# Storing slot rows in pieces of 32, reordering the last two columns, and moving one weighing to ScalarE

## The diff under test

Three edits. The slots' rows of a tile, four groups of 32 rows at four places of the output, were stored by one transfer with a three-dimensional address; now each group is a transfer of its own, and each of the two queues issues two groups of either tile. In the last block the order on TensorE ends hidden 14, hidden 15, result 13, result 14, result 15 instead of hidden 14, result 13, hidden 15, result 14, result 15, and VectorE interleaves the gates of columns 14 and 15. The first tile of the second block is weighed by ScalarE after the gate of column 2, not by VectorE.

```diff
-        def store_slots(engine, a):
-            engine.dma_start(out.rearrange("(b r) d -> b r d", r=S + NS)[a * (P // NS):(a + 1) * (P // NS), S:S + NS, :],
-                             orow[a][:, :]).then_inc(slots_stored, 16)
+        def store_slots(engine, a, half):
+            for g in (2 * half, 2 * half + 1):
+                row = (a * (P // NS) + g) * (S + NS) + S
+                engine.dma_start(out[row:row + NS, :], orow[a][NS * g:NS * (g + 1), :]).then_inc(slots_stored, 16)
...
@@ sync
-            sp.wait_ge(out_copied[1], copied_before(BLOCKS - 1) + 1)
-            store_slots(sp, 1)
+            for a in range(2):
+                sp.wait_ge(out_copied[a], copied_before(BLOCKS - 1) + 1)
+                store_slots(sp, a, 1)
...
-            sp.wait_ge(slots_stored, 16 * ST)
+            sp.wait_ge(slots_stored, 16 * B)
...
@@ scalar
             for n in range(1, K2):
                 gates(0, n, BIG * P, reuse=n > 1)
+                if n == FIRST_TURN_AT[0] - 3:
+                    weigh_first(first_row(1))
...
-            act.wait_ge(out_copied[0], copied_before(BLOCKS - 1) + 1)
-            store_slots(act, 0)
+            for a in range(2):
+                act.wait_ge(out_copied[a], copied_before(BLOCKS - 1) + 1)
+                store_slots(act, a, 0)
...
@@ vector
-                    if part == 2 and n == turn_at[a] - 3:
+                    if part == 2 and n == turn_at[a] - 3 and (a or turn_at is TURN_AT):
                         weigh(first_row(i + 1) + a, a % 2, of_slots=turned < BIG)
...
+            def last_block(i, width):
+                n = K2 - 2
+                for k in range(1, n):
+                    gates(i, k, width, i % 2, 0)
+                clamp(i, n, width)
+                take_larger(i, n, width)
+                clamp(i, n + 1, width)
+                gate_lo(i, n, width)
+                take_larger(i, n + 1, width)
+                gate_lo(i, n + 1, width)
...
@@ tensor
-            for n in range(1, K2):
+            for n in range(1, K2 - 2):
                 hidden(BLOCKS - 1, 0, n, 2 * P)
                 result(BLOCKS - 1, n - 1, 2)
-            result(BLOCKS - 1, K2 - 1, 2)
+            hidden(BLOCKS - 1, 0, K2 - 2, 2 * P)
+            pe.wait_ge(glo_done, K2 * BLOCKS - 2)
+            hidden(BLOCKS - 1, 0, K2 - 1, 2 * P)
+            for n in range(K2 - 3, K2):
+                result(BLOCKS - 1, n, 2)
```

More of the change, by code:

```diff
@@ L1385, in turn_beside, with clamp, take_larger, gate_lo @@
                 for a in range(turned):
-                    if part == 2 and n == turn_at[a] - 3:
+                    if part == 2 and n == turn_at[a] - 3 and (a or turn_at is TURN_AT):
                         weigh(first_row(i + 1) + a, a % 2, of_slots=turned < BIG)
+            def clamp(i, n, width):
+                dve.wait_ge(hidden_made, K2 * i + n + 1)
+                nc.vector.tensor_scalar(gate[n % 2][:, 0:width], HIDDEN[n % 2][:, 0:width], -1.0, 1.0, ALU.max, ALU.min
+                                        ).then_inc(clamped, 1)
+            def take_larger(i, n, width):
+                h = HIDDEN[n % 2][:, 0:width]
+                dve.wait_ge(squared, K2 * i + n + 1)
+                nc.vector.tensor_tensor(h, gate[n % 2][:, 0:width], h, ALU.max).then_inc(gated, 1)
+            def gate_lo(i, n, width):
+                dve.wait_ge(ghi_done, K2 * i + n + 1)
+                nc.vector.tensor_tensor(gs[n % 2][:, LO, 0:width], HIDDEN[n % 2][:, 0:width],
+                                        gs[n % 2][:, HI, 0:width].bitcast(F32), ALU.subtract).then_inc(glo_done, 1)
             def gates(i, n, width, par, turned=BIG, turn_at=TURN_AT):
-                h, g = HIDDEN[n % 2][:, 0:width], gate[n % 2][:, 0:width]
-                dve.wait_ge(hidden_made, K2 * i + n + 1)
-                nc.vector.tensor_scalar(g, h, -1.0, 1.0, ALU.max, ALU.min).then_inc(clamped, 1)
+                clamp(i, n, width)
                 turn_beside(i, n, 0, par, turned, turn_at)
-                dve.wait_ge(squared, K2 * i + n + 1)
-                nc.vector.tensor_tensor(h, g, h, ALU.max).then_inc(gated, 1)
+                take_larger(i, n, width)
                 turn_beside(i, n, 1, par, turned, turn_at)
-                dve.wait_ge(ghi_done, K2 * i + n + 1)
-                nc.vector.tensor_tensor(gs[n % 2][:, LO, 0:width], h, gs[n % 2][:, HI, 0:width].bitcast(F32), ALU.subtract
-                                        ).then_inc(glo_done, 1)
+                gate_lo(i, n, width)
                 turn_beside(i, n, 2, par, turned, turn_at)
@@ L1436, in _ @@
                     out_copy(i - 1, a)
-                block_of_rows(i, i % 2, width, turned)
+                if turned:
+                    block_of_rows(i, i % 2, width, turned)
+                else:
+                    last_block(i, width)
             out_copy(BLOCKS - 1, 1)
```

## The program it belongs to

```python
# attention: x (8, 8, 512, 64), state (8, 8, 32, 64); batch b gives 512 + 32 rows of 512
# 544 * 8 = 4352 rows; the 32 last rows of each batch ("slots") come from the state
a2 = softmax(scale * state @ x.T);  sread = a2 @ x
a  = softmax(scale * x @ state.T);  xread = a @ state
x = concat([xread, sread], axis=2) -> (4352, 512)
# experts: e = argmax(x @ w_gate); y = gate_w * eom * (relu(x @ w1[e]) @ w2[e])
# last part, on all 4352 rows:
def _moe2_ref(x, w_in, w_out):           # w_in (512, 2048), w_out (2048, 512)
    h = x @ w_in
    g = np.where(h >= 1, h, np.where(h <= -1, 0.0, (h + 1) ** 2 / 4.0))
    return (g @ w_out).astype(np.float32)
```

## Where the time went without the edit

| | us |
|---|---|
| time, median of 3 runs | 1325.86 (1325.83 to 1326.46) |
| the profiled execution's own time | 1325.65 |
| span of the profile | 1323.9 |
| TensorE busy with matmuls | 1304.4 (99%) |
| VectorE, ScalarE, GpSimd busy | 957.1, 409.6, 384.7 |
| chain that ended last: TensorE's share | 96% |
| VectorE's weighing (L1353), 30 times: least, median, most | 0.475, 0.489, 4.660 |
| issue of a 64 KB transfer (L345): median on ScalarE's queue, on SyncE's | 0.350, 0.432 |
| issue of the final 256 KB store (L368): ScalarE's queue, SyncE's | 1.172, 0.719 |
| last matmul ends; span ends | 1314.7; 1323.9 |

### One profiled run, no edit

The page is one execution under the profiler, slowest core; times in us unless marked ns, Lnnn a source line. Parts: engine busy times, 40 slices in busy tenths (PEclk is TensorE's granted clock), DMA queues, the critical chain, the costliest instruction groups (busy, mean ns, idle before and its releaser), DMA issues.

```text
span 1323.9 us, 20453 instructions
## 1 busy us (share of the span) xinstructions
PE 1304.4 (99%) x6383; PEld 1087.6 (82%) x6384; DVE 957.1 (72%) x2035; ACT 409.6 (31%) x640; POOL 384.7 (29%) x212
## 2 busy tenths in 40 slices
PE   8999999999999999999999999999999999999996
PEld 6999888888888888878888888888888888888886
DVE  4667879898999998867677576675775766757343
ACT  3456322222222222422222222222222222222232
POOL 2377472876681849270010100100001001010010
PEclk9999999999999999999999999999999999999999
DMA  6856445756762637530010100100100001010000
GB/s 153 250 168 194 153 140 135 181 150 170 167 184 87 182 120 223 160 112 17 16 40 16 40 17 16 40 16 16 40 16 32 16 16 40 16 40 1 0 32 17
DMA packets 104327, 113.44 MB, mean 86 GB/s; under 512 B 48984, under 2 KB 68440, under 8 KB 103768
## 3 DMA queue, kind: packets, MB, share of 16 engines
q1 hardware_dynamic: 62804, 64.57, 18.0%
q10 hardware_dynamic: 35012, 30.42, 8.4%
q0 software_dynamic: 6464, 17.86, 3.6%
HBM read 69.80 MB, written 43.02 MB: 85 GB/s over the span
## 4 chain that ended last, share of the span: by engine, by line
PE 96%; DVE 1%; DMA 1%; ACT 1%; SPq 0%; ACTq 0%; issue 0%; POOL 0%; DVEq 0%
PE area L1807 28%; PE area L1821 28%; PE area L1756 16%; PE area L1711 16%; PE area L1524 2%; PE area L1494 2%; PE area L1514 2%; PE area L1481 1%; PE area L1541 1%; DMA st_diag<-in_state 0%; PE area L1548 0%; PE area L1533 0%; SPq L373 0%; DVE yrow L1353 0%; DMA xin<-in_x 0%; ACTq L373 0%
## 5 line engine op out<-in xcount | busy, mean ns | idle before, releaser
L1821 PE MATMUL area<-W,gs 128*128 128x512 f32 x1632 | 394.1, 389 | 1.7 <-DVE gs L1398 1.7
L1807 PE MATMUL area<-ys,W 128*128 128x512 f32 (+1 forms) x1728 | 394.3, 377 | 0.0
L1807 PEld LDWEIGHTS area<-ys,W 128*128 128x128 f32 x1728 | 313.4, 188 | 61.1
L1821 PEld LDWEIGHTS area<-W,gs 128*128 128x128 f32 x1632 | 305.1, 188 | 65.3 <-DVE gs L1398 2.7
L1302 DVE STREAM_TRANSPOSE area<-hrow 32x256 f32<-32x256 f32 x576 | 262.6, 456 | 38.6 <-ACT hrow L768 30.0
L843 ACT ACTIVATE gate<-gate,half_col 128x512 f32<-128x512 f32 (+1 forms) x144 | 100.7, 700 | 379.0 <-DVE gate L1392 377.4
L1756 PE MATMUL area<-W,hs 128*128 x888 | 210.4, 392 | 0.1
L1392 DVE TENSOR_SCALAR gate<-area 128x512 f32<-128x512 f32 (+1 forms) x144 | 95.2, 661 | 155.9 <-PE area L1807 155.8
L650 POOL DMA_INDIRECT out<-orow,out_row x32 | 30.8, 963 | 593.4 <-ACT orow L859 505.1
L1711 PE MATMUL area<-W,xs 128*128 x864 | 201.9, 389 | 0.0
L1756 PEld LDWEIGHTS area<-W,hs 128*128 128x128 f32 x888 | 164.9, 188 | 40.5 <-issue 7.7
(11 more groups left out here) (217 smaller groups left out, 806.9 us busy)
## 6 DMA issues: line engine op xcount, KB each, us to landing
stage<-in_moe_w SPq DMA_DIRECT2D x64, 256.0 KB, 4.5
stage<-in_moe_w SPq DMA_DIRECT2D x16, 1024.0 KB, 6.7
sorted_y<-ytile ACTq DMA_DIRECT2D x38, 256.0 KB
tile_y<-ytile ACTq DMA_DIRECT2D x38, 256.0 KB
xtile<-slot_x ACTq DMA_DIRECT2D x144, 64.0 KB
yrow<-sorted_y SPq DMA_DIRECT2D x32, 256.0 KB, 2.6
xin<-in_x SPq DMA_DIRECT2D x60, 128.0 KB, 3.0
stage<-in_moe_w_in SPq DMA_DIRECT2D x4, 1024.0 KB, 5.2
```

The lines of the kernel that those rows point to most:

```text
L1807: last = nc.tensor.matmul(HIDDEN[n % 2][:, 0:width], wq[:, wp, :], ys[par][:, yp, k, 0:width], start=(k == 0 and wp == HI and yp == HI), s ...
L1821: last = nc.tensor.matmul(SUMS[a], gs[n % 2][:, gp, a * P:(a + 1) * P], W[:, q // 2 + 2, wp, at:at + DM], start=(n == 0 and gp == HI and w ...
```

## Expected

TensorE, busy 99% of the span and the longest leg of the chain of waits, was taken as the bound. Savings of 0.8 + 1.1 + 4.1 = 6.0 us gave 1319.9 us, range 1318.3 to 1322.2.

## Measured

The kernel needs nearly the same time, 0.47% less.

The changed kernel took 1319.86 us (median of 5 runs, 1319.21 to 1320.27) against 1325.86 us before; the ratio is 0.9953, 95% interval [0.9938, 0.9967]: faster by about 0.5%. Two more comparisons of the same two kernels, made with the experiments, gave 0.9943 [0.9930, 0.9957] and 0.9947 [0.9934, 0.9961].

What follows compares the result with a forecast made beforehand.

Steps and rivals of the forecast that it cites:

- First gap: TensorE's 0.69 us standstill before result 3, after VectorE's late weighing; moving that to idle ScalarE was to save 0.8 us.
- Second gap: TensorE's 1.00 us wait for the last column's gate before the last result; putting hidden 15 earlier was to save 1.1 us.
- Drain: The final stores after TensorE's last matmul: 16 transfer engines instead of 4 and earlier first issues were to save 4.1 us.
- Both terms for the data: Time for the final stores' 0.52 MB: 5.3 us in the old form, 1.4 us in the new, 3.9 less.
- all on one engine: Failure case for the final stores: 32 adjacent rows use a single engine at 25 GB/s, data 21 us, kernel 1340 us.
- 1.17 us for each small issue: Likelier miss at the final stores: each small issue costs this much, ScalarE's queue ends 3.5 us later, about 1322.5 us.

## Review

### Why the prediction was right

The prediction was 1319.9 us (1318.3 to 1322.2), faster; measured were 1319.86 us against 1325.86 (ratio 0.9953, interval 0.9938 to 0.9967). The direction and the mechanisms held. The agreement to 0.04 us is luck: the terms of the sum were 1.6 us too small together, and the two medians happened to differ by 1.6 us less than the change is worth.

The main cause of the gain is the shape of the final stores. With the new stores alone the kernel's drain, from the end of the last matmul to the end of the span, fell from 9.23 to 3.86 us, and its time to 0.9965 of before. The old stores, four groups of 32 rows in one transfer, used four DMA engines of 16: four small packets each, 99 to 106 GB/s when they ran steadily, at a DMA share of 0.27. When two groups went into a transfer it was two engines, 50 GB/s and a drain of 14.46 us; when the old pair of stores wrote plain rows to a spare tensor it was 16 engines and 3.34 us; with the rows laid out so that the outermost count was 32, in the same kind of three-dimensional transfer, 3.72 us.

Point by point:

- **First gap** ("0.8 us", from VectorE's 4.66 us weighing in the first block). Right: 0.84 us up to the end of the gap with the weighing alone moved, and 0.13 us more later, as the 12 matmuls after the gap took 2.88 us and not 3.02: 0.97 in all. The prediction did not say why the weighing lasted 4.66 us where the median is 0.489. It was held until a GpSimd subtraction was done: with that subtraction halved (4.60 to 2.41 us) it lasted 2.45 us. ScalarE did it in 0.73 us, from 586.33, beside the end of one GpSimd operation and the first 0.2 us of the subtraction (from 586.86). The Trainium skill, in "SBUF — State Buffer", section "Who interferes with whom", says that VectorE's two-port modes, which a tensor-scalar operation can enter, and GpSimd exclude each other at a shared pair of ports of SBUF (the on-chip memory), the later one blocked for the whole instruction of the first, while ScalarE never waits. The traces agree: GpSimd had started 0.23 us ahead of VectorE's 4.66 us, 0.24 ahead of its 2.45 us. That ScalarE doesn't wait is shown better by one of its gate steps, of the same size and also from SBUF to SBUF: it took its 0.72 us in the kernel before from 578.70, inside a GpSimd subtraction of 4.63 us from 578.48.
- **Second gap** ("1.1 us", hidden 15 ahead of results 13 and 14). Right, 1.28 us with the order alone. The wait was 1.00 us; the rest is that the six matmuls after it took 1.66 us instead of 1.55 and lacked the 0.16 us of overlap that a run without a wait has with the matmuls ahead of it. The prediction had column 15's gate end 0.5 us before result 14; it was 0.43: the gate's last step ended at 1312.46, and result 14 at 1312.89 by the spacing of the last 18 matmuls. The first matmul of the last result started at 1312.72, so the true slack was 0.26. The gain rests on VectorE's interleaving as much as on TensorE's order; with VectorE's gates one after the other a wait of 0.41 us was left and 0.63 us of the gain.
- **Drain** ("4.1 us"). The mechanism, 4 engines against 16, was right; the size was 5.4 us. Both terms for the data were too small. The prediction divided 0.52 MB by the 100 GB/s of the steady part, 5.3 us; the trace had the old data flow over 13 slices of 0.6 us, 7.8 us, since in the first four of them it came at 14 to 48 GB/s. For the new data the prediction had 1.4 us, from the 350 to 440 GB/s of plain stores; they took 2.75 us, five slices of 0.55, at 253 to 280 GB/s in the full ones, with the 16 engines up to 0.97 busy. Old minus new was 5.0 us instead of 3.9, which is most of the miss. The issues were as foreseen, eight of 0.36 to 0.45 us from two queues; the last ended 1.8 us after the last matmul, against 1.5 before, and with one queue the drain was 5.38 us.
- **What the sum left out.** The stretch ahead of the change isn't constant. The first result of the dense part began at 576.17 us in the trace of before and at 578.00 in that of the changed kernel, and at up to 580.21 in a later one of the same program. With 7.6 us from the three edits (5.37 + 1.28 + 0.97) and 1.83 of later start, the two traces differ by 5.8 us. Taken three times, the difference of the medians was 6.0, 7.9 and 6.7 us; set against 7.6, that puts the changed kernel's start 1.6 us later, 0.3 earlier and 0.9 later than that of before. No fixed shift goes with the change, but a small one on average is not ruled out, and why the loads of x come later in some executions stays open.
- **The ways in which it could have failed** (all on one engine, 1340 us; 1.17 us for each small issue, 1322.5 us) did not occur: the eight stores used all 16 engines, and an issue took 0.36 to 0.45 us. The price of the second doesn't follow from its own terms: 3.5 us on top of 1319.9 is 1323.4, and nothing says where the other 0.9 us goes. Too few engines is a real danger all the same: a kernel that moves the same rows in four transfers of two groups took 1329.53 us, 3 us more than the one before.

### What to carry to other kernels

Count the small packets of a transfer in the DMA view, or read its share of 16 engines in the steady part (from 1316 to 1317 us, at the beginning of the old stores' data, it read 0.34, more than the four engines' 0.25, at only 25 GB/s). When a store's outermost count was 4 or 2, it ran on 4 or 2 engines, and as it was the last thing that happened, that was paid in full. Cut it into plain pieces and spread the issues over two queues, or lay out the data so that the outermost count is a multiple of 16 (32 and 128 were tried here). For changes of one or two microseconds, cut the traces at marks around the place: the three edits, each measured alone, added up to the whole within 0.1 us there, while whole times of one program differed by up to 4 us.

### What was not expected of the hardware

- Transfers confined to few engines also begin slowly: 14 to 48 GB/s for the first 2.4 us with four engines, 7 to 45 GB/s for the first 5 us with two (steady: 52), where plain stores reached 350 GB/s in their second slice of 0.55 us. The three other kernels with the old stores show it too, with slices of 4 to 63 GB/s ahead of the steady 100. Why is open.
- A store of 32 pieces of four rows, the pieces' rows 2 x 544 rows apart, moved its data as fast as one of plain rows, 372 GB/s at its peak against 350. Its issues took 0.62 and 0.67 us against 0.33 and 0.34, and it landed 2.5 us after the issue's start against 2.1, which is the 0.4 us between their drains.
- VectorE's weighing ended 0.29 us after GpSimd's subtraction, whichever length that had. VectorE's gate steps, which read PSUM (the memory of TensorE's sums), kept their 0.70 us beside GpSimd's 4.6 us operations.
